# Local attention in bands of 32 queries and 38 keys, two bands to a transpose

**Trace summary.** How to read it: one execution, slowest core, us unless ns; L and a number is a source line. 1 busy time by engine, 2 the same in 40 slices (tenths; PEclk the granted TensorE clock), 3 DMA queues, 4 the chain that set the end, 5 groups by cost and what they waited for, 6 DMA issues and landing times.

```text
span 771.9 us, 14262 instructions
## 1 busy us (share of the span) xinstructions
PE 693.0 (90%) x4896; PEld 626.6 (81%) x4897; DVE 444.6 (58%) x964; ACT 299.1 (39%) x731; POOL 169.2 (22%) x178
## 2 busy tenths in 40 slices
PE   5898877788999999999999999419999999999993
PEld 4687666667999989989899898319899999899892
DVE  5348999995222746727647378814373665365350
ACT  5236676775221221212223112204363665455331
POOL 5205766744000010010000101320203203302101
PEclk9999899988999999999999999758999999999997
DMA  7825566633001002020010240023564665565300
GB/s 231 190 90 156 172 183 186 194 122 131 19 0 42 1 13 28 0 41 0 0 41 0 76 183 15 27 69 124 167 215 128 237 227 181 180 219 179 141 1 35
DMA packets 53615, 81.95 MB, mean 106 GB/s; under 512 B 10445, under 2 KB 28719, under 8 KB 53456
## 3 DMA queue, kind: packets, MB, share of 16 engines
q1 hardware_dynamic: 49088, 70.34, 29.5%
q0 software_dynamic: 4496, 11.19, 4.4%
HBM read 71.91 MB, written 11.18 MB: 108 GB/s over the span
## 4 chain that ended last, share of the span: by engine, by line
PE 75%; DVE 11%; issue 7%; DMA 4%; ACT 1%; POOL 1%; SPq 0%; DVEq 0%; ACTq 0%; POOLq 0%
PE ps L726 26%; PE ps L812 15%; PE ps L827 15%; PE ps L733 13%; PE ps L609 3%; DMA w_raw<-in_w3t 2%; DVE inv_all L1144 2%; PE ps L801 1%; DVE sum_all L1139 1%; DVE x_t L1169 1%; DVE max_d L1128 1%; DVE pl L1119 1%; DVE nmax_l L1123 1%; DVE wo_s L1090 1%; DVE inv_all L1146 1%
## 5 line engine op out<-in xcount | busy, mean ns | idle before, releaser
L726 PE MATMUL ps<-x_s,w_s 128*128 128x384 f32 x1152 | 200.9, 334 | 0.7 <-issue 0.7
L726 PEld LDWEIGHTS ps<-x_s,w_s 128*128 128x128 f32 x1152 | 199.9, 188 | 1.3 <-issue 0.9
L812 PE MATMUL ps<-x_s,w_s 128*128 128x320 f32 (+2 forms) x768 | 114.4, 311 | 5.1 <-issue 5.1
L812 PEld LDWEIGHTS ps<-x_s,w_s 128*128 128x128 f32 x768 | 113.5, 194 | 6.3 <-issue 5.9
L827 PE MATMUL ps<-w_s,h_s 128*128 128x512 f32 x504 | 116.3, 391 | 0.0
L827 PEld LDWEIGHTS ps<-w_s,h_s 128*128 128x128 f32 x504 | 94.1, 188 | 19.2
L733 PE MATMUL ps<-w3o_s,h_s 128*128 128x512 f32 x432 | 100.4, 391 | 0.0
L1207 DVE CUSTOM_DVE_ANT_0 junk<-x_sb,wg 128x512 f32<-128x512 f32 x136 | 93.7, 689 | 4.3 <-DVE logits L1207 1.3
L1200 DVE TENSOR_TENSOR p_sb<-a_sb,ps 128x384 f32<-128x384 f32 x48 | 26.6, 555 | 120.4 <-ACT a_sb L983 112.4
L733 PEld LDWEIGHTS ps<-w3o_s,h_s 128*128 128x128 f32 x432 | 80.6, 188 | 16.5
L1310 DVE SCALAR_TENSOR_TENSOR h_s<-ps,h_s 128x320 fp32r<-128x320 f32 (+2 forms) x64 | 30.9, 483 | 99.3 <-ACT h_s L1048 99.3
(11 more groups left out here) (128 smaller groups left out, 763.3 us busy)
## 6 DMA issues: line engine op xcount, KB each, us to landing
e_raw<-in_ew SPq DMA_DIRECT2D x16, 2048.0 KB, 8.6
qk_b<-in_qk SPq DMA_DIRECT2D x16, 582.0 KB, 3.8
vw_b<-in_v SPq DMA_DIRECT2D x16, 315.0 KB
v_b<-in_v SPq DMA_DIRECT2D x16, 288.0 KB
x_rows<-x_sb SPq DMA_DIRECT2D x18, 256.0 KB, 4.2
w_raw<-in_w3t SPq DMA_DIRECT2D x8, 512.0 KB, 6.0
w_raw<-in_w SPq DMA_DIRECT2D x16, 256.0 KB, 4.0
wo_raw<-in_wo SPq DMA_DIRECT2D x8, 256.0 KB, 5.2
```

The costliest lines, as they stand in the source:

```text
L726: mm = nc.tensor.matmul(ps[:, 2 * (f % 2) + w, 0:C], w_s[:, s, col:col + P], x_s[:, r, k, :], start=(k == 0 and n == 0), stop=(k == KD - 1 ...
L812: mm = nc.tensor.matmul(ps[:, f % 2, 0:width], w_s[:, s, k * FF + f * P:k * FF + (f + 1) * P], x_s[:, r, k, 0:width], start=(k == 0 and n ...
```

**Old kernel.**

| What | us |
|---|---|
| median of three runs | 771.39 |
| the profiled execution | 771.9 span |
| stretch 100 to 130 us: VectorE busy | 29.24 of 30 |
| the same stretch: TensorE busy | 23.99 |
| the same stretch: ScalarE busy | 21.66 |
| the same stretch: GpSimd busy | 20.51 |
| the same stretch: TensorE's granted clock, share of full speed | 0.94 |
| nine window transposes of one pair, TensorE, from 110.48 us | 1.18 |
| the whole span: TensorE busy | 693.0 (90%) |
| the whole span: VectorE busy | 444.6 (58%) |

**Task.**

```python
q_d = q.reshape(B, H, Sd, factor, D).mean(axis=3)   # k_d, v_d alike; factor 4
out_up = np.repeat(sm_attn(q_d, k_d, v_d), factor, axis=2)
mask = np.abs(pos[:, None] - pos[None, :]) < factor
scores = np.where(mask, scale * np.matmul(q, k.transpose(0, 1, 3, 2)), -1000000000.0)
scores = scores - np.max(scores, axis=-1, keepdims=True)
attn = np.exp(scores)
attn = attn / (np.sum(attn, axis=-1, keepdims=True) + 1e-09)
return (out_up + np.matmul(attn, v)).astype(np.float32)
...
a = x @ w1
b = x @ w2
h = a * b @ w3
return (h @ w_out).astype(np.float32)
...
expert_idx = np.argmax(x @ w_gate, axis=1)
ye = np.maximum(xe @ w1[e], 0.0) @ w2[e]   # per expert, times its gate
```

**Patch.** The local attention goes by bands of 32 queries and 38 keys instead of windows of 64 and 70. Two bands of one head stand on 64 partitions, so that the scores of a pair are nine columns of 38, all in one PSUM bank, and the mask, maximum, sum and normalisation go over 342 columns in one instruction each. Each place in the tile of probabilities is 64 wide, the upper part zero, so that one transpose takes two places: five transposes instead of nine, in three groups instead of four. The score and value matmuls become twice as many and half as large. v arrives as overlapping windows laid out beforehand. The nine exponents on ScalarE stay nine instructions, 38 columns wide.

```diff
+    LW = QW // 2
+    KW = LW + 2 * PAD
+    NH = (NW + 1) // 2
+    KR = QW + KW
...
-        GROUPS = ((3, range(0, 4), ()), (4, range(4, 8), ()), (7, range(8, NW), range(0, ND)),
-                  (3, (), range(ND, 2 * ND)))
+        GROUPS = ((3, range(0, 4), ()), (4, range(4, NH), range(0, ND)), (7, (), range(ND, 2 * ND)))
...
+        PLACES = [NH * (n % 2) + n // 2 for n in range(NW)]
...
-                for w in range(NW):
-                    o = ps[:, w // SL_A, (w % SL_A) * KW:(w % SL_A + 1) * KW]
-                    for h in (slice(0, DH), slice(DH, D2)):
-                        mm = nc.tensor.matmul(o[h], qk_b[b][h, 0, PAD + QW * w:PAD + QW * (w + 1)],
-                                              qk_b[b][h, 1, QW * w:QW * w + KW], start=True, stop=True)
+                for n_, w in enumerate(PLACES):
+                    for half in range(2):
+                        q0 = QW * w + LW * half
+                        for h in range(2):
+                            r = slice(DH * h, DH * (h + 1))
+                            o = slice(QW * h + LW * half, QW * h + LW * (half + 1))
+                            mm = nc.tensor.matmul(ps[o, 0, n_ * KW:(n_ + 1) * KW], qk_b[b][r, 0, PAD + q0:PAD + q0 + LW],
+                                                  qk_b[b][r, 1, q0:q0 + KW], start=True, stop=True)
...
+                    for n, w in enumerate(windows, len(tiles)):
+                        rows = KR if 2 * w + 1 < NW else KW
+                        tr = nc.tensor.transpose(ps[0:rows, bank, P * n:P * (n + 1)],
+                                                 pl[b][:].rearrange("p w k -> p (w k)")[:, P * w:P * w + rows], ident[:])
...
-                for w in range(NW):
-                    for h in range(2):
-                        r = slice(DH * h, DH * (h + 1))
-                        mm = nc.tensor.matmul(ps[r, 5 + w // 8, QW * (w % 8):QW * (w % 8 + 1)], vw_b[b][:, w, r],
-                                              ptl[:, w, QW * h:QW * (h + 1)], start=True, stop=True)
+                for n_ in range(NW):
+                    odd, w = n_ % 2, n_ // 2
+                    k = slice(QW * odd, QW * odd + KW)
+                    for half in range(2):
+                        o = QW * w + LW * half
+                        for h in range(2):
+                            r = slice(DH * h, DH * (h + 1))
+                            c = QW * h + LW * half
+                            mm = nc.tensor.matmul(ps[r, 5 + odd, o:o + LW], vw_b[b][k, w, half, r],
+                                                  ptl[k, w, c:c + LW], start=True, stop=True)
...
             def pair(i, b, n, ahead=2):
                 if ahead == 2:
                     scores(i + 2, b, n + 1)
-                transposes(i, b, (3,))
                 values_local(i, b, n)
...
             def exp_local(i, b):
+                act.wait_ge(s_lmax, i + 1)
                 for w in range(NW):
...
+                    ex = scaled(pl[b][:, w, 0:KW], pl[b][:, w, 0:KW], ACT.Exp, bias=nmax_l[:, w:w + 1])
+                ex.then_inc(s_lexp, 1)
...
-                for bank, (w0, w1_) in enumerate(HALVES):
-                    stt(pl[b][:, w0:w1_, :], ps[:, bank, 0:(w1_ - w0) * KW].rearrange("p (w k) -> p w k", k=KW),
-                        SCALE, band[:, w0:w1_, :], ALU.mult, ALU.add).then_inc(s_masked, 1)
-                for half, (w0, w1_) in enumerate(HALVES):
-                    dve.wait_ge(s_masked, i * 2 + half + 3)
-                    nc.vector.tensor_reduce(nmax_l[:, w0:w1_], pl[b][:, w0:w1_, :], AX_X, ALU.max, negate=True
-                                            ).then_inc(s_lmax, 1)
+                probs = pl[b][:, :, 0:KW]
+                stt(probs, ps[:, 0, 0:NW * KW].rearrange("p (w k) -> p w k", k=KW),
+                    SCALE, band[:], ALU.mult, ALU.add).then_inc(s_masked, 1)
+                dve.wait_ge(s_masked, i + 2)
+                nc.vector.tensor_reduce(nmax_l[:], probs, AX_X, ALU.max, negate=True).then_inc(s_lmax, 1)
...
-                local = ps[:, 5:7, :].rearrange("p b c -> p (b c)")[:, 0:S]
-                stt(x_t[:, hp, bass.ds(batch * S, S)].rearrange("p (q r) -> p q r", r=FACTOR),
-                    up[:].unsqueeze(2).to_broadcast([P, SD, FACTOR]), 1.0 / FACTOR,
-                    local.rearrange("p (q r) -> p q r", r=FACTOR), ALU.mult, ALU.add).then_inc(s_olfree, 1)
+                o = x_t[:, hp, bass.ds(batch * S, S)].rearrange("p (q r) -> p q r", r=FACTOR)
+                for odd, (q0, q1) in enumerate(((0, NH * QW // FACTOR), (NH * QW // FACTOR, SD))):
+                    local = ps[:, 5 + odd, 0:(q1 - q0) * FACTOR].rearrange("p (q r) -> p q r", r=FACTOR)
+                    done = stt(o[:, q0:q1], up[:, q0:q1].unsqueeze(2).to_broadcast([P, q1 - q0, FACTOR]), 1.0 / FACTOR,
+                               local, ALU.mult, ALU.add)
+                done.then_inc(s_olfree, 1)
```

More of the change, by code:

```diff
@@ L59, in leave, with attention_moe_kernel @@
         self.enter(0, 0)
-def attention_moe_kernel(nc, qk, v, w1, w2, w3t, wo, wg_rows, wgt, ew1, ew2, out):
+def attention_moe_kernel(nc, qk, v, vwin, w1, w2, w3t, wo, wg_rows, wgt, ew1, ew2, out):
     PAIRS, _, _, SP_ = qk.shape
@@ L79, in attention_moe_kernel @@
     NW = S // QW
-    KW = QW + 2 * PAD
+    LW = QW // 2
+    KW = LW + 2 * PAD
+    NH = (NW + 1) // 2
+    KR = QW + KW
     QD, ND = 48, SD // 48
@@ L115, in attention_moe_kernel @@
     qk_b = [at(f"qk_b{b}", [P, 2, SP_], F32, AT + 4672 * b) for b in range(2)]
[L116 to L119, removed]
+    vw_b = [at(f"vw_b{b}", [KR, NH, 2, D2], F32, AT + 9344 + 5120 * b) for b in range(2)]
+    v4_b = [at(f"v4_b{b}", [HD, 2, FACTOR, D2], F32, AT + 19584 + 4096 * b) for b in range(2)]
+    ptl = at("ptl", [KR, NH, P], F32, AT + 27776)
+    ptd = at("ptd", [HD, 2 * ND, P], F32, AT + 30336)
     x_t = at("x_t", [P, KD, N], F32, FO)
@@ L128, in attention_moe_kernel @@
     vm = [at(f"vm{b}", [HD, 2, D2], F32, TMP + 2560 + 1024 * b) for b in range(2)]
-    pl = [at(f"pl{b}", [P, NW, KW], F32, (TMP + 4608, FIX)[b]) for b in range(2)]
+    pl = [at(f"pl{b}", [P, NW, QW], F32, (TMP + 4608, FIX)[b]) for b in range(2)]
     pd = [at(f"pd{b}", [P, ND, SD], F32, (TMP + 7136, FIX + 2528)[b]) for b in range(2)]
@@ L212, in attention_moe_kernel @@
         ps = ctx.enter_context(nc.psum_tensor("ps", [P, 8, 512], F32))
-        SL_A = (NW + 1) // 2
-        HALVES = ((0, SL_A), (SL_A, NW))
-        GROUPS = ((3, range(0, 4), ()), (4, range(4, 8), ()), (7, range(8, NW), range(0, ND)),
-                  (3, (), range(ND, 2 * ND)))
+        GROUPS = ((3, range(0, 4), ()), (4, range(4, NH), range(0, ND)), (7, (), range(ND, 2 * ND)))
         NG = len(GROUPS)
         FOLD_BANK = 5
-        O_D = NW * QW - 512
+        PLACES = [NH * (n % 2) + n // 2 for n in range(NW)]
+        O_D = (NW - NH) * QW
         s_const = sem("s_const")
@@ L321, in load_vw @@
             def load_vw(i, b):
-                sp.dma_start(vw_b[b][:], bass.AP(v.tensor, i * (SP_ * D2),
-                                                 [[D2, KW], [QW * D2, NW], [1, D2]])).then_inc(s_vw[b], 16)
+                for odd, n in ((0, NH), (1, NW // 2)):
+                    sp.dma_start(vw_b[b][QW * odd:QW * odd + KW, 0:n], vwin[i, odd, :, 0:n]).then_inc(s_vw[b], 16)
             load_w3(0, 0)
@@ L445, in _ @@
             chain.link(nc.gpsimd.memset(band[:], 0.0))
-            for h in range(2):
-                t = band[h * QW:(h + 1) * QW]
+            for b in range(2):
+                chain.link(nc.gpsimd.memset(pl[b][:], 0.0))
+            for quarter in range(4):
+                t = band[quarter * LW:(quarter + 1) * LW]
                 select(t, ALU.is_ge, NEG, 0, [[0, NW], [1, KW]], -1)
                 select(t, ALU.is_ge, NEG, 2 * PAD, [[0, NW], [-1, KW]], 1)
-                select(t, ALU.is_ge, NEG, -PAD, [[QW, NW], [1, KW]], 0)
-                select(t, ALU.is_ge, NEG, S - 1 + PAD, [[-QW, NW], [-1, KW]], 0)
+                if quarter % 2 == 0:
+                    select(t[:, 0:1], ALU.is_ge, NEG, -PAD, [[0, 1], [1, KW]], 0)
+                else:
+                    last = PLACES.index(NW - 1)
+                    select(t[:, last:last + 1], ALU.is_ge, NEG, KW - 1 - PAD, [[0, 1], [-1, KW]], 0)
             chain.link(nc.gpsimd.memset(ident[:], 0.0))
@@ L622, in scores_local @@
                 pe.wait_ge(s_qk[b], n * 16 + 16)
-                pe.wait_ge(s_masked, i * 2 + 2)
+                pe.wait_ge(s_masked, i + 1)
                 settled(pe)
-                for w in range(NW):
-                    o = ps[:, w // SL_A, (w % SL_A) * KW:(w % SL_A + 1) * KW]
-                    for h in (slice(0, DH), slice(DH, D2)):
-                        mm = nc.tensor.matmul(o[h], qk_b[b][h, 0, PAD + QW * w:PAD + QW * (w + 1)],
-                                              qk_b[b][h, 1, QW * w:QW * w + KW], start=True, stop=True)
+                for n_, w in enumerate(PLACES):
[6 more added lines that the diff above has]
```

(44 more changed lines are left out.)

**Forecast.** VectorE bounds the loop at 8.0 us a pair; after the change TensorE would, at 7.4. Saving 0.6 over fifteen pairs is 9 us, less about 1 for the first two: 762 us, 8 times in 10 between 751 and 774.

**After the run.** The kernel now needs 5.8% more time.

The changed kernel takes 817.7 us (811.5 to 819.47, 4 runs), the kernel before 771.59 us in the same session: ratio 1.0582, 95% interval 1.0544 to 1.0621. It is slower by 46 us, outside the predicted range of 751 to 774. The profiled execution has a span of 817.6 us.

A forecast was written before the change was run, and what follows sets the result against it.

The forecast's parts named there:

- VectorE bounds the loop, and 1.54 us a pair come off it, less 0.12: Attention loop: VectorE, at 8.0 us a pair, loses 1.54 through narrower scores, regains 0.12 from a split sum; about 6.6.
- Small matmuls cost about 2.0 us for the scores and 2.0 for the values, and TensorE becomes the slower engine: Local scores and values at 25 to 28 ns a record: 1.4 us more, transposes 0.45 less; TensorE 6.4 to 7.3 a pair.
- Whatever the loop gives back reaches the end, 762 us: After about fifteen pairs TensorE is almost always busy, so the loop's 9 us saving should shorten the whole kernel.
- 771.4 less 9 and plus 1: Fifteen pairs each save 0.6 us, 9 in all; the first two, sharing TensorE with the folds, cost about 1 more.
- The load of v's windows, which the sum put at nothing: Load of v for the local attention: the prediction has no term for it, only for VectorE, TensorE and ScalarE.
- The strongest way to the slow side: a fixed 36 ns for a matmul, 779 us: Rival: small matmuls cost a fixed 36 ns, TensorE holds the loop at about 8.5 us a pair; slower overall had 0.17.

**Why the prediction was wrong.**

The main cause: the changed kernel loads v's windows as 38 rows, these loads keep about two of the 16 DMA engines busy for long stretches (busy share 0.13) while the others stand idle, and what is behind them in the queue comes late. With the same 38 rows loaded as 32 and 6, in two loads, the kernel takes 763.5 us instead of 817.7; with 48 rows loaded, ten of them unused, 762.67 us. The kernel before, with nothing but its 70-row load cut into 62 and 8, takes 829.79 us (one run) instead of 771.31. So the cut of this load is enough to make either kernel slow, and its repair is enough to make the changed one faster than before (with 48 rows a ratio of 0.9878, 0.9832 to 0.9923).

How two DMA engines stop the loop: ScalarE begins each step of the loop with the high part of a piece of the dense weights, and its instructions keep their order. That piece is loaded right behind v's windows. It landed 4.0 us after its issue before the change and 13.7 after it (medians), and ScalarE waited 74.1 us for it between 70 and 225 us of the changed kernel. The exponents, the normalisation on VectorE (55.7 us of waits for ScalarE), the next scores and values and so the next loads all follow from there: 11.2 us a pair instead of 8.0. In long stretches the DMA engines moved about 50 GB/s (most slices 43 to 62), one tenth busy, against up to 397 GB/s when all worked. At some 26 GB/s for each of the two (half of 53, the commonest slice), v's 342 KB of a pair alone are 6.5 us of their time, and, if each also takes a sixteenth of the other 1126 KB loaded for a pair, some 9.3 us, which is an estimate from these rows. By this estimate the two engines are busy for most of the 11.2 us of a pair. That the order of the queue is only a part was seen with the weights issued ahead of v: the kernel still took 806.71 us (one run), the weights still landed after a median of 13.8 us, and between 70 and 230 us TensorE waited 28.8 us for v's windows, for which it never waited there in the changed kernel.

The Trainium skill, "DMA: Bandwidth & Descriptors", section "Why a DMA increments its semaphore by 16 and not by 1", states that a load goes over the largest number of engines, up to 16, that divides the slowest dimension of both its sides. By that, as an estimate, 38 and 62 rows get 2 engines, 70 rows 14, and 32 and 48 rows 16. The traces agree: a busy share of 0.13 with 38 rows (123.81 to 125.10 us) and of 0.14 with 62 (126.5 to 130 us), where two engines of 16 are 0.125, and between 75 and 150 us no such plateau with 48 rows or with 32 and 6. The engine numbers themselves are not in the profile.

Where the 46 us lie, by the two traces: the folding of the weights ahead of the attention ends 7.5 us later (72.6 instead of 65.1 us), since a load of its weights, issued behind the first windows of v, took 19.42 us for 13.89 before (with 48 rows it takes 14.23, and the folding ends at 65.4 us); from there to the first dense matmul it is 159.1 us instead of 123.6; and the first of six groups of 192 dense matmuls takes 35.61 us instead of 33.55, with a granted clock of 0.50 between 225 and 235 us. Of the 45.7 us between the spans 45.1 are in these three.

The steps of the prediction, one by one.

*VectorE bounds the loop, and 1.54 us a pair come off it, less 0.12.* In sum this nearly held. Mask, maximum and sum take 0.50 to 0.51 us each where 0.47 was estimated, the last sum into x_t 0.81 in two instructions. The product with the reciprocal was read from one pair, 0.82 us; between 70 and 190 us its mean was 1.22 before and is 0.63 with 48 rows. With 48 rows VectorE is busy 27.66 of 30 us between 100 and 130 us, and a pair takes 7.11 us instead of 8.0: about 6.55 busy us a pair for 7.8 before, so 1.25 came off where 1.42 was forecast.

*Small matmuls cost about 2.0 us for the scores and 2.0 for the values, and TensorE becomes the slower engine.* This term was mis-sized. At full clock 72 records of scores take 0.84 us (1.29 for 36 before) and 72 of values 1.35 (1.27 before). With the transposes (1.18 us for nine before, 0.91 for five) these fall from 3.74 to 3.10 us, where the sum had them rise by 0.95. With 48 rows TensorE is busy 24.97 of 30 us and VectorE 27.66, so TensorE is not the slower of the two.

*Whatever the loop gives back reaches the end, 762 us.* That 7.4 us a pair and 762 us come close to what the repaired kernel does (7.11 and 762.67) is luck; the prediction's own terms, 771.4 less 9 and plus 1, add up to 763. With 48 rows the loop gives back more than forecast: from the end of the folding to the first dense matmul it is 110.1 us instead of 123.6. Of these 13.4 us 9.2 are left at the end (spans of 762.7 and 771.9 us). The first group of dense matmuls takes 35.97 us instead of 33.55, with a granted clock of 0.71 between 175 and 185 us, which loses 2.4; some 1.8 are lost elsewhere. A TensorE priced too dear stood for these losses. Within VectorE time also moved: with 48 rows the product of the means' probabilities, 0.92 us on the mean before, takes 1.59, and the step of three columns ahead of it (inv_all) 0.41 instead of 1.03. In both kernels the longer of the two lies beside instructions of GpSimd; that these hold it up was not tested.

*The load of v's windows, which the sum put at nothing.* This is the step that failed, and it was not even written down: that everything but the engines lies off the path. The sum held only engines; the diff also changed a load from 70 rows to 38, with slightly more bytes (342 KB instead of 315) in longer runs, which looks like an easier load. Its row in the profile, 315 KB on the queue that also brings the weights, was there to be asked how long it takes and who stands behind it. In its place the runs showed a loop of 11.2 us a pair that waits for the loads, and 55 us less with the same load as 48 rows.

*The strongest way to the slow side: a fixed 36 ns for a matmul, 779 us.* The slow side came, but not that way, and by far more.

TensorE's clock fell too, 0.67 between 100 and 130 us and 0.61 between 130 and 160, where TensorE stood still for lack of weights and of exponents. It followed the wait and did not start it: with 48 rows it is 0.89 and 0.83 there with the same matmuls. But it lengthens the round: in the chain from 132.28 us the scores of the means, the local scores and the values take 5.30 us at a granted clock of 0.50, where at full clock they take 0.95, 0.84 and 1.35. So some 2.2 of the 22.3 us of that round of two pairs are the clock's.

**What to carry to other kernels.**

When a change gives a load a new shape, ask over how many DMA engines its row count spreads, and not only how many bytes it has: here 38 rows went over about two engines, and 32 and 6, or 48 with ten unused, over enough of them to turn 817.7 us into 763. Then ask who stands behind it in the queue, since the engine that waits may want another tensor altogether. In these traces the sign was a stretch in which the DMA engines were one tenth busy at a steady low rate, while a load of 256 KB took 13.7 us to land instead of 4.0.

**What the runs showed that was not expected.**

Small matmuls were cheaper than expected: 36 score matmuls of 38 columns, 64 rows by 32 columns of weights, took 0.84 us at full clock, 23 ns each and 12 ns a record, while the 18 of 70 columns, with 64 columns of weights, took 1.29 us, 72 ns each. A queue that was backed up showed in two places: as a long landing (13.7 us in the changed kernel) or, in the kernel before with 62 and 8 rows, as an issue that itself takes up to 8.742 us, with the load behind it landing in 4.8 (median).
